# The hidden tile of a mixture of experts is transposed by VectorE instead of TensorE

### Which function is being tuned?

```python
# x: 2304 x 512, w1: 8 x 512 x 1024, w2: 8 x 1024 x 512, all float32
for e in range(E):
    for k in range(2):
        mask = top2[:, k] == e
        h = np.maximum(x[mask] @ w1[e], 0.0)
        out[mask] += top2_w[mask, k, None] * (h @ w2[e])
```

### What was edited?

VectorE takes the first product out of PSUM with sixteen transposes, one for each pair of a quarter of the tokens and a quarter of each group of 128 columns; each turns eight squares of 32 x 32 into the float32 tile `ht` in SBUF. The tile `h_sb`, the relu pass and TensorE's eight transposes are gone. ScalarE's high parts are now relu of `ht`, VectorE's low parts are max(ht, 0) minus the high parts. The first product of block b waits for the turn of block b - 1, because both use banks 1 and 2.

```diff
-        h_sb = sb("h_sb", [P, F], F32, m)
+        ht = sb("ht", [P, FC, P], F32, m)
...
             def h_high(b):
+                act.wait_ge(sm["ht_done"], CREDIT + b + 1)
+                act.wait_ge(sm["s2_done"], CREDIT + b)
                 for n in range(2):
-                    act.wait_ge(sm["ht_done"], CREDIT + b * 2 + n + 1)
-                    act.wait_ge(sm["s2_done"], CREDIT + b)
-                    copy(ht_hi[:, n * 4:n * 4 + 4, :], ps[:, 3 + n, :].rearrange("p (k r) -> p k r", k=4), "hhi_done")
+                    part = slice(n * 4, n * 4 + 4)
+                    nc.scalar.activation(ht_hi[:, part, :], ht[:, part, :], ACT.Relu).then_inc(sm["hhi_done"], 1)
...
             with act.Fori(1, BLOCKS) as b:
-                relu(b)
+                act.wait_ge(sm["s1_done"], CREDIT + (b + 1) * FH)
                 x_high(b + 1)
...
+            def h_turn(b):
+                dve.wait_ge(sm["s1_done"], CREDIT + (b + 1) * FH)
+                dve.wait_ge(sm["hlo_done"], CREDIT + 2 * b)
+                for q in range(4):
+                    for c in range(4):
+                        rows, to = slice(32 * q, 32 * q + 32), slice(32 * c, 32 * c + 32)
+                        tr = nc.vector.transpose(
+                            ht[to, :, 32 * q:32 * q + 32],
+                            ps[rows, 1:1 + FH, :].rearrange("p n (k c i) -> p (n k) c i", c=4, i=32)[:, :, c, :])
+                tr.then_inc(sm["ht_done"], 1)
+
             def h_low(b):
                 for n in range(2):
+                    part = slice(n * 4, n * 4 + 4)
                     dve.wait_ge(sm["hhi_done"], CREDIT + b * 2 + n + 1)
-                    nc.vector.tensor_tensor(ht_lo[:, n * 4:n * 4 + 4, :], ps[:, 3 + n, :].rearrange("p (k r) -> p k r", k=4),
-                                            ht_hi[:, n * 4:n * 4 + 4, :].bitcast(F32),
-                                            ALU.subtract).then_inc(sm["hlo_done"], 1)
+                    nc.vector.scalar_tensor_tensor(out=ht_lo[:, part, :], in0=ht[:, part, :], scalar=0.0,
+                                                   in1=ht_hi[:, part, :].bitcast(F32), op0=ALU.max,
+                                                   op1=ALU.subtract).then_inc(sm["hlo_done"], 1)
 
             x_low(0)
+            h_turn(0)
             x_low(1)
             h_low(0)
             with dve.Fori(1, BLOCKS) as b:
+                h_turn(b)
                 x_low(b + 1)
                 h_low(b)
...
                 pe.wait_ge(sm["chunk_lo"], CREDIT + need * NCH)
+                pe.wait_ge(sm["ht_done"], CREDIT + b)
                 for n in range(FH):
...
             with pe.Fori(1, BLOCKS) as b:
                 first(b)
                 x_transpose(b + 1)
                 second(b - 1)
-                h_transpose(b)
             second(BLOCKS - 1)
```

More of the change, by code:

```diff
@@ L237, in build_program @@
             idx_ready scattered pad_ready padded tab_done
-            chunk_lo x_loaded xt_done xhi_done xlo_done s1_done relu_done ht_done hhi_done hlo_done
+            chunk_lo x_loaded xt_done xhi_done xlo_done s1_done ht_done hhi_done hlo_done
             s2_done y_ev y_stored ot_last
@@ L582, in _ @@
             load_x(1)
-            relu(0)
+            act.wait_ge(sm["s1_done"], CREDIT + FH)
             x_high(1)
@@ L1100, in second @@
                 mm.then_inc(sm["s2_done"], 1)
[L1102 to L1108, removed]
             pe.wait_ge(sm["tab_done"], CREDIT + 4)
@@ L1114, in _ @@
             x_transpose(1)
-            h_transpose(0)
             with pe.Fori(1, BLOCKS) as b:
```

### Where does the old version spend its time?

How to read it: one execution, slowest core, us unless ns; L and a number is a source line. 1 busy time by engine, 2 the same in 40 slices (tenths; PEclk the granted TensorE clock), 3 DMA queues, 4 the chain that set the end, 5 groups by cost and what they waited for, 6 DMA issues and landing times.

```text
span 1466.1 us, 25552 instructions
## 1 busy us (share of the span) xinstructions
PE 1367.1 (93%) x8296; PEld 1162.9 (79%) x8297; DVE 616.4 (42%) x1471; ACT 538.4 (37%) x1026; POOL 417.8 (28%) x368
## 2 busy tenths in 40 slices
PE   6999899889882899999999999998689999999999
PEld 5878778778772788888888888887579998999898
DVE  5877877887854111111111111111464434343432
ACT  4666666666551222222222222222122232222222
POOL 5443364364332004150432505220541010101000
PEclk9999999999985899999999999999799999999999
DMA  6545355454423216464463755531622010101000
GB/s 188 156 128 157 112 172 160 125 177 144 127 70 124 71 37 228 129 228 157 157 208 109 240 175 163 190 125 37 206 87 65 0 64 0 64 0 64 0 22 22
DMA packets 67531, 171.88 MB, mean 117 GB/s; under 512 B 9232, under 2 KB 13456, under 8 KB 67472
## 3 DMA queue, kind: packets, MB, share of 16 engines
q0 software_dynamic: 25792, 79.70, 17.0%
q1 hardware_dynamic: 27856, 66.23, 14.1%
q10 hardware_dynamic: 13824, 25.17, 5.3%
HBM read 143.51 MB, written 27.53 MB: 117 GB/s over the span
## 4 chain that ended last, share of the span: by engine, by line
PE 87%; DVE 5%; DMA 3%; POOL 2%; issue 2%; ACT 1%; ACTq 1%; POOLq 0%; DVEq 0%; SPq 0%
PE ps L1011 6%; PE ps L1086 6%; PE ps L1088 6%; PE ps L1087 6%; PE ps L1097 5%; PE ps L1099 5%; PE ps L1098 5%; PE ps L1026 5%; PE ps L1164 4%; PE ps L1163 4%; PE ps L1162 4%; PE ps L1146 4%; PE ps L1148 4%; PE ps L1147 4%; PE ps L1002 3%; PE ps L1003 2%
## 5 line engine op out<-in xcount | busy, mean ns | idle before, releaser
L428 POOL TENSOR_TENSOR w_lo<-w_raw,w_hi 128x1024 fp32r<-128x1024 f32 x64 | 153.3, 2403 | 148.6 <-DMA w_hi<-chunks 110.5
L868 DVE TENSOR_TENSOR ht_lo<-ps,ht_hi 128x512 fp32r<-128x512 f32 x86 | 55.4, 686 | 259.5 <-ACT ht_hi L468 259.5
L731 DVE TENSOR_REDUCE row_max<-ps 128x1 f32<-128x576 f32 x160 | 120.6, 754 | 85.8 <-PE ps L1003 83.5
L493 ACT ACTIVATE e_sb<-ps,stat,exp_scale 128x576 f32<-128x576 f32 x160 | 133.9, 837 | 27.0 <-DVE stat L742 26.8
L1086 PE MATMUL ps<-w_hi,xb_hi 128*128 x344 | 140.6, 409 | 2.5 <-DVE xb_lo L862 2.5
L1097 PE MATMUL ps<-w_hi,ht_hi 128*128 x344 | 139.6, 406 | 2.5 <-DVE ht_lo L868 2.5
L1087 PE MATMUL ps<-w_lo,xb_hi 128*128 x344 | 136.8, 398 | 0.0
L1088 PE MATMUL ps<-w_hi,xb_lo 128*128 x344 | 136.6, 397 | 0.0
L1099 PE MATMUL ps<-w_hi,ht_lo 128*128 x344 | 135.9, 395 | 0.0
L1098 PE MATMUL ps<-w_lo,ht_hi 128*128 x344 | 135.8, 395 | 0.0
L1146 PE MATMUL ps<-xt_hi,w_hi 128*128 (+1 forms) x384 | 132.4, 345 | 3.3 <-DVE xt_lo L901 1.7
(11 more groups left out here) (178 smaller groups left out, 2601.6 us busy)
## 6 DMA issues: line engine op xcount, KB each, us to landing
w_raw<-chunks SPq DMA_DIRECT2D x80, 512.0 KB, 3.6
w_hi<-chunks POOLq DMA_DIRECT2D x16, 2048.0 KB, 12.0
xb<-x_routed ACTq DMA_DIRECT2D x45, 256.0 KB, 2.8
y_routed<-y_sb ACTq DMA_DIRECT2D x43, 256.0 KB, 2.2
k_raw<-k SPq DMA_DIRECT2D x32, 288.0 KB, 3.1
q_pair<-q POOLq DMA_DIRECT2D x32, 288.0 KB, 3.8
k_hi<-k POOLq DMA_DIRECT2D x32, 288.0 KB, 4.6
w_hi<-chunks POOLq DMA_DIRECT2D x16, 512.0 KB, 6.9
```

### What were the times without the change?

| | |
|---|---|
| time, median of 3 runs | 1459.73 us (1458.94 to 1460.99) |
| profiled execution | 1467.72 us, span 1466.1 us |
| TensorE busy | 1367.1 us (93% of the span) |
| VectorE busy | 616.4 us (42%) |
| ScalarE busy | 538.4 us (37%) |
| GpSimd busy | 417.8 us (28%) |
| chain that ended last | PE 87%, DVE 5%, DMA 3% |

### What did the forecast say?

TensorE sets the pace, but the next first product must wait for VectorE's turn and xb_lo: +37 us over 42 blocks, plus some 4 us for the first block. Predicted 1500 us, range 1440 to 1550.

### What happened to the run time?

Run time went up by 7.8%.

The changed kernel took 1572.73 us (median of 4 runs, 1565.42 to 1579.49), the kernel before 1459.34 us beside it. The ratio is 1.0778, with a 95% interval from 1.0741 to 1.0814: 113 us slower. The profiled execution has a span of 1577.9 us, 111.8 us more than before.

A forecast was written before the change was run, and what follows sets the result against it.

The forecast's parts named there:

- makes each block 0.9 us longer: Expert stage: VectorE lets the next first product start at about 729.5 instead of 728.60; +37 us over 42 blocks.
- What is removed is worth 0.8 us a block: TensorE's eight hidden-tile transposes: removing them saves 0.80 us per block, 34 us over 43 blocks, if nothing else binds.
- The turn can't hide: Between two first products: turn and xb_lo (0.69 us) must finish first; TensorE could go on at 727.80, VectorE allows 729.5.
- Sixteen transposes at 417 ns, 6.7 us in all: VectorE's turn: 32 x 256 transposes, estimated from passes reading PSUM at 1.07 ns per element, take 6.7 us a block.
- The strongest way to the other side: VectorE's turn: overlapping transposes cost 0.33 us each, turn 5.3 us, kernel ends near 1440 us; chance of faster 0.20.
- Handoffs of 0.15 us in all: Chain from first product through turn and xb_lo to the next first product: handoffs add 0.15 us a block.
- The first block, put at 4 us: First block of the expert stage: no second product covers the turn, which adds some 4 us.

### Why was the prediction right on the sign and wrong on the size?

The main cause: sixteen VectorE transposes (7.34 us) and the pass that makes the low part of the next block's input (0.69 us) stand in a row between two first products, where TensorE has only about 6 us of other work. TensorE waits 2.5 us in each block for them, and in 16 of 40 blocks its granted clock falls to half shortly after the wait. With the same transposes on VectorE, but with first products that alternate between two pairs of PSUM banks and inputs split one block earlier, so that TensorE no longer waits for either, the kernel took 1433.16 us, against 1572.73 with the waits and about 1459.5 before.

The prediction had this chain, and forecast that it makes each block 0.9 us longer. What failed is the sum: the turn (the sixteen transposes) and the handoffs were put 1.0 us too low, and the clock was not in it at all. Of the 42 intervals between the 43 first products, the first two are special; the other 40 are called steady here.

- **What is removed is worth 0.8 us a block: right.** TensorE's eight transposes were put at 0.80 us, and the block before at 12.45 us; it measures 12.49. With only half of the VectorE transposes, or with the waits taken out, most steady intervals took 11.63 us, 0.86 less, and the kernel ended at 1431.28 and 1433.16 us.
- **The turn can't hide, because the next first product needs both the free banks and a low part made behind the turn: right.** It is what the waits show: 39 waits of about 2.5 us on that low part between 500 and 1100 us, and next to nothing else.
- **Sixteen transposes at 417 ns, 6.7 us in all: too low by 0.67 us.** 417 ns was read off full-width passes that read PSUM. A transpose of 32 x 256 takes 446 ns, and the next starts 13 ns after it ends. The cost per element was nearly right (1.04 ns instead of 1.07, by a run with half-size transposes); the fixed part is about 180 ns, not 143 (280 - 128 x 1.07). The strongest way to the other side, neighbours that overlap, did not come about, because each of the sixteen changes its partitions; with each one cut into two that share them, the two took 0.53 us instead of 0.65.
- **Handoffs of 0.15 us in all: too low by 0.35 us.** In one block's timeline, matmul to VectorE took 0.13 us (804.27 to 804.40), turn to the next pass 0.03, and that pass to the matmul that waited for it 0.34 (812.46 to 812.80). Together with the turn this makes the block 1.9 us longer and not 0.9: about 76 us over the 40 steady intervals, where 36 were forecast.
- **The clock was left out of the sum.** In 16 of 40 blocks the first product behind the wait ran in part at half clock (granted clock 0.50, and 0.43 us from matmul to matmul, where 0.23 is usual), 1.54 us a block, 25 us in all. With idle transposes on TensorE in the wait the clock stayed whole, every steady interval was 14.4 us, and the kernel took 1546.22 us, 26.5 us less.
- **The first block, put at 4 us: too low.** The first two intervals were longer by 9.9 us, where the forecast comes to about 5. In the first, TensorE waited 8.10 us for VectorE instead of 0.88; in the second, the granted clock was 0.50 at first, until about 501 us, where the kernel before had 1.00 there.

Forecast 36 + 5, measured 76 + 25 + 10 = 111 us: the mechanism and the sign stood, the terms of the chain were too small, and one that follows from the wait itself was missing. It is the missing one that carried the time out of the range of 1440 to 1550 us: 1459.5 + 76 + 10 gives about 1546 us, close to the 1546.22 us of the run with the wait filled. The forecast's own numbers had TensorE waiting 1.7 us a block (from 727.80 to 729.5). What the clock does with such a wait is not shown: 0.4 us, in the run with half-size transposes, left it whole in the steady blocks, and 2.5 us did not.

### What carries over to other kernels?

Work that moves to an idle engine is free only where the order lets it be late: count the chain from the last reader to the next writer of the same banks, with everything that the engine's own order puts behind it, and set that against what the busy engine has to do meanwhile. If the chain is longer, take the wait away with banks that the change itself has freed, and let the small pass that gates the next product go ahead of the long one (here both were done at once, for 1433.16 us instead of 1572.73; neither was tried alone). And where a wait on TensorE is forecast, price the clock beside it.

### What did the runs show of the hardware that was not expected?

- With a wait of 2.5 us in every block TensorE dropped to half clock in 16 of 40 blocks, and with one of 3.6 us, in a single run, in all 40; with 0.4 us of wait, or with the wait of 2.5 us filled by twenty transposes of the identity, in none of the steady blocks. The slow matmuls (granted clock 0.50, 1.2 of 2.4 GHz; 0.43 us from start to start instead of 0.23) begin only after TensorE has started again, 0.5 to 1.5 us behind the end of the wait.
- Two VectorE passes that read two SBUF tiles each (the new low parts) took 1.29 us together when alone, but up to 4.57 us beside GpSimd's subtractions in the run without the waits (5.48 in the run with idle transposes), where the old form, which read PSUM and SBUF, took 1.29 us in every block, with GpSimd at work or not. The Trainium skill (SBUF — State Buffer, section SBUF: two separate sides) says that a VectorE instruction with two SBUF inputs and a GpSimd instruction that reads SBUF exclude each other through a shared port; the trace agrees, with 1.29 us for two passes while GpSimd was idle. It cost the changed kernel nothing; without the waits it is what still holds up five of 40 blocks.
- A matmul that has waited for VectorE starts 0.34 us (0.39 in every fourth block) after the end of the pass that it waited for, more than the 0.13 us from a matmul's end to a waiting VectorE.
